# One kernel of attention, experts and MLP: where the first head is prepared, where the experts' transposes stand, and the order of the MLP's ends

**Profile.** How to read it: one execution, slowest core, us unless ns; L and a number is a source line. 1 busy time by engine, 2 the same in 40 slices (tenths; PEclk the granted TensorE clock), 3 DMA queues, 4 the chain that set the end, 5 groups by cost and what they waited for, 6 DMA issues and landing times. The chain is left out here.

```text
span 733.3 us, 13069 instructions
## 1 busy us (share of the span) xinstructions
PE 708.5 (97%) x4017; PEld 605.7 (83%) x4017; DVE 557.5 (76%) x896; ACT 489.1 (67%) x918; POOL 330.2 (45%) x303
## 2 busy tenths in 40 slices
PE   4999999999999999999999999999999999999996
PEld 3899999999998688888888878788887888878884
DVE  7899999989997776358981362688878778887884
ACT  6788888878877646369972463666566566666662
POOL 7788688689641630000000000255545745457453
PEclk9999999999999999999999999999999999999998
DMA  3811111113162378059890000223233432234221
GB/s 124 300 50 45 53 49 49 47 51 136 36 233 102 102 235 296 34 188 346 323 348 0 0 29 0 58 91 110 86 100 94 152 105 95 86 94 165 86 85 58
DMA packets 40530, 85.05 MB, mean 116 GB/s; under 512 B 5584, under 2 KB 9840, under 8 KB 40496
## 3 DMA queue, kind: packets, MB, share of 16 engines
q1 hardware_dynamic: 37776, 77.01, 31.2%
q0 software_dynamic: 2000, 6.98, 2.9%
q10 hardware_dynamic: 720, 0.64, 0.3%
HBM read 76.82 MB, written 6.68 MB: 114 GB/s over the span
## 5 line engine op out<-in xcount | busy, mean ns | idle before, releaser
L603 POOL TENSOR_TENSOR hres<-hexp,hres 128x512 f32<-128x512 f32 x46 | 59.6, 1296 | 304.5 <-DVE hres L1282 304.4
L675 ACT ACTIVATE pTh<-psA 128x384 fp32r<-128x384 f32 x192 | 83.8, 490 | 38.6 <-PE psA L1390 37.1
L956 DVE TENSOR_TENSOR pTl<-psA,pTh 128x384 fp32r<-128x384 f32 x192 | 97.9, 551 | 11.9 <-ACT pTh L675 10.4
L1384 PE MATMUL psA<-K,Q 128*128 128x384 f32 x384 | 91.8, 362 | 3.3 <-ACT K L712 1.4
L949 DVE TENSOR_SCALAR_CACHE_REDUCE psA<-psA 128x768 f32<-128x768 f32 x96 | 91.7, 956 | 3.0 <-PE psA L1384 3.0
L659 ACT ACTIVATE probs<-psA,negmax 128x768 f32<-128x768 f32 x96 | 87.3, 910 | 2.5 <-DVE psA L949 2.5
L1230 DVE TENSOR_TENSOR wil<-rawi,wih 128x512 fp32r<-128x512 f32 x48 | 78.0, 1628 | 6.7 <-ACT wih L794 6.7
L866 ACT ACTIVATE habs<-psA 128x512 f32<-128x512 f32 x48 | 28.7, 597 | 76.8 <-PE psA L1646 76.8
L1214 DVE SCALAR_TENSOR_TENSOR hTl<-psA,hTh 128x512 fp32r<-128x512 f32 x32 | 21.4, 686 | 73.3 <-ACT hTh L774 72.9
L606 POOL TENSOR_TENSOR hsum<-hsum,hres 128x512 f32<-128x512 f32 x46 | 69.6, 1513 | 8.9 <-POOL hres L603 8.9
L1660 PE MATMUL psA<-woh,sh 128*128 128x512 f32 x184 | 72.1, 392 | 0.7 <-DVE sl L1299 0.7
(11 more groups left out here) (244 smaller groups left out, 1643.8 us busy)
## 6 DMA issues: line engine op xcount, KB each, us to landing
w2s<-in_moe_w SPq DMA_DIRECT2D x9, 2048.0 KB, 10.5
w1s<-in_moe_w SPq DMA_DIRECT2D x9, 2048.0 KB, 9.7
rawi<-in_moe_w_in SPq DMA_DIRECT2D x48, 256.0 KB, 2.7
rawo<-in_moe_w_out SPq DMA_DIRECT2D x48, 256.0 KB, 2.7
raw<-in_qk SPq DMA_DIRECT2D x16, 384.0 KB, 3.0
vs<-in_v SPq DMA_DIRECT2D x16, 192.0 KB, 2.4
x_rows<-X SPq DMA_DIRECT2D x1, 1728.0 KB, 6.4
x_rows<-X SPq DMA_DIRECT2D x1, 1512.0 KB, 5.5
```

What stands on the lines that cost most here:

```text
L675: nc.scalar.activation(pTh[u // TPGR % 2][:, g * TPH:(g + 1) * TPH, u % TPGR * P:(u % TPGR + 1) * P], psA[2][:, g, 0:HALF].rearrange("p (t ...
L956: V.tensor_tensor(pTl[u // TPGR % 2][:, g * TPH:(g + 1) * TPH, cols], psA[2][:, g, 0:HALF].rearrange("p (t n) -> p t n", t=TPH), pTh[u // ...
L1384: last = T.matmul(psA[u % 2][:, h, 0:HALF], qs[par][:, cols], ks[par][:, h * HALF:(h + 1) * HALF], start=start, stop=not start)
```

**Old kernel.**

| what | value |
|---|---|
| time, median of 3 | 734.33 us (734.22 to 736.65) |
| time of the profiled execution | 735.5 us, span 733.3 us |
| PE busy | 708.5 us (97%) |
| DVE, ACT, POOL busy | 557.5, 489.1, 330.2 us |
| PE busy in 0 to 10, 10 to 16, 16 to 20 us | 3.23, 4.67, 2.09 us |
| PE busy in 20 to 300 us | 274.96 us of 280 |
| PE busy in 300 to 420, 420 to 733 us | 119.49, 304.10 us |
| granted TensorE clock in 0 to 16, 16 to 20, 20 to 30, 30 to 40 us | 1.00, 0.92, 0.86, 1.00 |
| four 128x512 products in an expert's tile, start to start of the next four | 0.91 us |
| expert tiles (split of the hidden layer: 32 instructions, two a tile) | 16 |

**Computes.**

```python
# q, k, v: (2, 8, 768, 64); x: 1536 tokens of 512
q_bucket, k_bucket = hash6(q @ proj), hash6(k @ proj)
scores = where(q_bucket == k_bucket, q @ k.T / 8, -1e9)
x = softmax(scores) @ v                      # heads side by side: 1536 x 512
e = argmax(x @ w_gate + modality_bias[modality_id])
x = gate * (relu(x @ w1[e]) @ w2[e])         # 8 experts, 512 -> 1024 -> 512
h = x @ w_in                                 # 512 -> 2048
g = maximum(h, 0) + log1p(exp(-abs(h)))
out = g @ w_out                              # 2048 -> 512
```

**Patch.**

- The first head's high part of q and its bit rows (ACT), and the low part (DVE), are made in two halves of the columns; the scores of its first three tiles wait for the first half alone, the fourth for the second.
- The load of head 2's q and k is issued ahead of the moves of head 1's bit rows, not behind them.
- PE gets 11 products whose result nobody reads (`spare`): 7 before the first hash, 2 and 2 around head 1's hash.
- In an expert's tile the transposes of the hidden layer's first half and of the previous output stand before the last two of the w1 products, and those of the second half after the first four w2 products. ACT and DVE take the halves in the matching order.
- In the MLP's first two and last two steps ACT and DVE do the softplus ahead of the splits of the weights, or each step's splits together; the products wait for the low parts only where they use them.

```diff
@@ -335,6 +335,7 @@
                     sp.wait_ge(scores_done, 1)
+                    sp.wait_ge(first_low, 2)
                 sp.dma_start(raw[par][:, :], qk[i]).then_inc(raw_in[par], 16)
...
@@ -369,6 +370,7 @@
             load_v(1, 1)
+            load_raw(2, 0)
             sp.wait_ge(zeroed, 4)
...
@@ -386,7 +388,8 @@
                     move_rows(i - 2, i % 2)
-                load_raw(i, i % 2)
+                if i > 2:
+                    load_raw(i, i % 2)
                 load_v(i, i % 2)
...
@@ -701,16 +704,22 @@
             high_k(0, 0)
-            nc.scalar.activation(Q1[0][0:D, :], raw[0][0:D, :], ACT.Copy, scale=-SCALE).then_inc(first_high, 1)
-            act.wait_ge(zeroed, 4)
-            act.wait_ge(bits_ready, 1)
-            for n in range(PIECES):
-                nc.scalar.activation(Q2[0][D:D + ROWS, n * SHARE:(n + 1) * SHARE], bits[0][n * STRIP:n * STRIP + ROWS, :],
-                                     ACT.Copy).then_inc(first_q_rows, 1)
+            def first_head(half):
+                cols = slice(half * HALF, (half + 1) * HALF)
+                nc.scalar.activation(Q1[0][0:D, cols], raw[0][0:D, cols], ACT.Copy, scale=-SCALE).then_inc(first_high, 1)
+                act.wait_ge(zeroed, 4)
+                act.wait_ge(bits_ready, 1)
+                for n in range(half * PIECES // 2, (half + 1) * PIECES // 2):
+                    nc.scalar.activation(Q2[0][D:D + ROWS, n * SHARE:(n + 1) * SHARE], bits[0][n * STRIP:n * STRIP + ROWS, :],
+                                         ACT.Copy).then_inc(first_q_rows, 1)
+            first_head(0)
             act.wait_ge(bits0k_ready, 1)
...
                                      ACT.Copy).then_inc(first_k_rows, 1)
+            first_head(1)
             high_k(1, 1)
...
@@ -850,22 +859,26 @@
                     g = first + i
+                    take_rows(g, 0)
                     take_y(g - 1)
-                    take_rows(g)
-                    take_h(g, psA[2], tA_done, tB_done, g)
+                    take_h(g, psA[2], tA_done, tB_done, g, (0,))
                     high_x2(g - 1, nc.scalar.snap(col, min_val=0, max_val=B * S))
...
                     act.reg_alu(nxt, nxt, upto_e, ALU.min)
+                    take_rows(g, 1)
                     high_x(g + 1, nc.scalar.snap(nxt, min_val=0, max_val=B * S))
...
-            def softplus(k, u):
+                    take_h(g, psA[2], tA_done, tB_done, g, (1,))
+
+            def softplus(k, u, between=False):
...
                 nc.scalar.activation(hexp[u][:, :], habs[u][:, :], ACT.Exp, scale=-1.0).then_inc(e_done, 1)
+                if between:
+                    high(k - 1, 1 - u)
                 act.wait_ge(e_done, k + 1)
...
@@ -893,13 +906,11 @@
                 if type(k) is int and k == 0:
+                    softplus(k, u)
                     split_wi(LAG, u)
-                    softplus(k, u)
                     return
                 split_wo(k - 1, 1 - u)
-                if type(k) is int and k == 1:
-                    high(k - 1, 1 - u)
-                softplus(k, u)
+                softplus(k, u, between=(type(k) is int and k == 1))
                 if not (type(k) is int and k == 1):
...
@@ -912,7 +923,7 @@
                     mlp_step(k, k % 2)
-                    if k == 0:
+                    if k == 1:
                         high_x2(final, nc.scalar.snap(col, min_val=0, max_val=B * S))
...
@@ -923,7 +934,6 @@
                 split_wo(k, k % 2)
-            for k in range(STEPS - 2, STEPS):
                 high(k, k % 2)
...
@@ -1270,24 +1284,28 @@
                     g = first + i
-                    low_h(g, psA[2])
+                    low_h(g, psA[2], (0,))
                     low_x2(g - 1, nc.vector.snap(col, min_val=0, max_val=B * S))
...
                     low_x(g + 1, nc.vector.snap(nxt, min_val=0, max_val=B * S))
+                    low_h(g, psA[2], (1,))
...
                 ends = type(k) is int and k in (0, STEPS - 1)
-                if ends:
+                if ends and k:
                     dve.wait_ge(u_done, k + 1)
-                    V.tensor_tensor(hres[u][:, :], hexp[u][:, :], hres[u][:, :], ALU.subtract).then_inc(c_end if k else c_done, 1)
+                    V.tensor_tensor(hres[u][:, :], hexp[u][:, :], hres[u][:, :], ALU.subtract).then_inc(c_end, 1)
                 dve.wait_ge(l_done, k + 1)
...
                 V.scalar_tensor_tensor(hsum[u][:, :], hps[u], 0.0, hlog[u][:, :], ALU.max, ALU.add).then_inc(sum_done, 1)
+                if ends and not k:
+                    dve.wait_ge(u_done, k + 1)
+                    V.tensor_tensor(hres[u][:, :], hexp[u][:, :], hres[u][:, :], ALU.subtract).then_inc(c_done, 1)
                 if ends:
...
@@ -1312,15 +1330,21 @@
                 if type(k) is int and k == 0:
+                    softplus(k, u)
                     split_wi(LAG, u)
-                    softplus(k, u)
+                    return
+                if type(k) is int and k == 1:
+                    dve.wait_ge(e_done, k + 1)
+                    V.tensor_scalar(hres[u][:, :], hexp[u][:, :], 1.0, -1.0, ALU.add, ALU.add).then_inc(u_done, 1)
+                    split_wo(k - 1, 1 - u)
+                    low(k - 1, 1 - u)
+                    dve.wait_ge(l_done, k + 1)
+                    V.scalar_tensor_tensor(hsum[u][:, :], hps[u], 0.0, hlog[u][:, :], ALU.max, ALU.add).then_inc(sum_done, 1)
+                    split_wi(k + LAG, u)
                     return
                 split_wo(k - 1, 1 - u)
-                if type(k) is int and k == 1:
-                    low(k - 1, 1 - u)
                 softplus(k, u)
-                if not (type(k) is int and k == 1):
-                    low(k - 1, 1 - u)
+                low(k - 1, 1 - u)
                 if not (type(k) is int and k >= STEPS - LAG):
...
@@ -1371,11 +1394,14 @@
                     if type(i) is int and i == 0:
-                        pe.wait_ge(first_q_rows, PIECES)
+                        pe.wait_ge(first_q_rows, PIECES // 2)
                         pe.wait_ge(first_k_rows, PIECES - 1)
...
                         pe.wait_ge(rows_in[par], moved(i, par))
+                if type(s) is int and s == TPGR:
+                    pe.wait_ge(first_low, 2)
+                    pe.wait_ge(first_q_rows, PIECES)
                 if not (type(s) is int and s < 2):
...
@@ -1465,13 +1491,22 @@
+            def spare(times):
+                for n in range(times):
+                    T.matmul(psA[2][:, n % 2, :], ones_b[:, :], ones_b[:, :].unsqueeze(1).broadcast_to([P, 4, P]), start=True, stop=True)
+            pe.wait_ge(consts, 4)
+            spare(7)
             pe.wait_ge(proj_ready, 1)
...
             last.then_inc(z0k_done, 1)
+            spare(2)
             hash_qk(1, 1)
+            spare(2)
             scores(0, 0, 0)
...
@@ -1555,20 +1590,19 @@
-            def w1_products(e, g):
-                pe.wait_ge(xl_ready, g - 1)
-                for half, done in ((0, hA_done), (1, hB_done)):
+            def w1_products(e, half, part, cs=range(DC)):
+                fs = slice(half * F // 2, (half + 1) * F // 2)
+                x, w = ((xth, w1h), (xtl, w1h), (xth, w1l[e % RING]))[part]
+                if part == 0:
                     pe.wait_ge(w1h_ready, 2 * e + half + 1)
-                    fs = slice(half * F // 2, (half + 1) * F // 2)
-                    first = True
-                    for x, w in ((xth, w1h), (xtl, w1h), (xth, w1l[e % RING])):
-                        if w is not w1h:
-                            pe.wait_ge(w1_split, 2 * e + half + 1)
-                        for c in range(DC):
-                            last = T.matmul(psA[1][:, half, :], x[:, c, :], w[:, c, fs], start=first, stop=(w is not w1h and c == DC - 1))
-                            first = False
-                    last.then_inc(done, 1)
+                elif part == 2:
+                    pe.wait_ge(w1_split, 2 * e + half + 1)
+                for c in cs:
+                    last = T.matmul(psA[1][:, half, :], x[:, c, :], w[:, c, fs], start=(part == 0 and c == 0),
+                                    stop=(part == 2 and c == DC - 1))
+                if part == 2 and DC - 1 in cs:
+                    last.then_inc((hA_done, hB_done)[half], 1)
...
@@ -1588,6 +1622,8 @@
                         T.matmul(ps7[:, :], hTh[:, f, :], w2l[e % RING][:, f, :], start=False, stop=False)
+                        if turning and f == 1:
+                            turn_h(g, 1)
                     pe.wait_ge(low, g)
...
@@ -1623,17 +1659,22 @@
                     g = first + i
-                    w1_products(e, g)
+                    pe.wait_ge(xl_ready, g - 1)
+                    for part in range(3):
+                        w1_products(e, 0, part)
+                    for part in range(2):
+                        w1_products(e, 1, part)
+                    w1_products(e, 1, 2, range(0, 2))
                     turn_h(g, 0)
```

(40 more changed lines are left out.)

**Estimate beforehand.** The prediction took PE, busy for 97% of the span, to set the pace. Start 3.5, experts 3.7 and MLP 1.8 us sum to 9.0 us, so 725.3 us; likeliest 726 us, range 721.5 to 730.5.

**Effect.** New time over old: 0.9942, so faster.

| | us, median (lowest to highest) | ratio to the kernel before, 95% interval |
|---|---|---|
| before | 734.65 (733.32 to 736.65) | |
| after | 730.58 (728.56 to 731.71) | 0.9942 (0.9928 to 0.9955) |

The change is worth 4.1 us or 0.6%, about half of the 8.3 us forecast. The profiled execution took 731.37 us. Three lines of its page: span, PE, and the granted clock in 40 slices of 18.2 us.

The account below looks back on a forecast made before the run.

Parts of the forecast that it names:

- because what follows is bound by PE too: Whole kernel: PE is busy for 97% of the span, so time saved where PE idles or restarts stays saved.
- the start: First heads' scores and hash: 0.6 us from earlier first scores, 1.9 us from head 2's load, about 1 us of pace; 3.5 us.
- the experts: Waits for hidden-row copies and relu around the first w2 product: 0.25 us less per tile, 3.7 us over 15 tiles.
- the MLP: Three PE waits of 0.68, 0.66 and 0.66 us, each with 0.1 us restart; about 0.2 left of two: 1.8 us gained.
- first scores 1.0 us earlier: At the start, first scores released by ACT's bit rows, which have less work ahead of them: 0.6 us gained.
- the 1.9 us wait for head 2's raw q and k: Head 2's hash waited 1.91 us for this load, now issued some 6 us sooner: 1.9 us gained.
- no low clock behind it: Four score products after head 2's wait took 1.61 us, not 0.94; without the gap about 1 us comes back.
- The way to a slower kernel: Spare products bring the lower clock earlier and 10 us longer, costing 5 us; with split transposes, 740 us; slower: chance 0.04.
- the split transposes that it feared: In the experts' tiles, PE restarts twice per tile, 0.3 us more each, costing 4.5 us.

**Why the prediction was wrong.**

The forecast was 726.0 us, in a range up to 730.5; 730.58 us came, and the gain was 4.1 us, not the 8.3 of the forecast. The direction was right. The step that failed is the first: that a gain at PE stays "because what follows is bound by PE too". What followed the start was bound by a DMA. Of the 3.5 us forecast for the start 0.4 remained; that is most of what was missed, and the experts and the MLP each brought 0.6 us less than forecast.

**Main cause.** Head 2's scores need its hash bits as rows of the key tile. They are moved by small DMAs, issued behind a 2,048 KB load of the first expert's weights, and PE gets them 1 to 1.5 us after that load has landed, near 35 us. Before the change PE got there only 0.16 us ahead of them. The change brought PE to the last tile of head 1 4.0 us earlier, but the rows only 0.7 us: a new wait of 3.30 us (the head 2 scores start at 34.95 us, 5.38 us behind the last of head 1). With that load issued some 38 us later in the changed kernel, and nothing else different but a few register instructions, the wait was gone (1.92 us between the two starts) and the kernel took 725.27 us, not 730.58. Beside these runs the kernel before took 734.92 us, and 734.49 with the start of the change alone; with the load moved it took 733.06, and 729.23 with that same start. The start is worth 3.8 us where the rows are in time, and 0.4 us where they are not. Beside the late load the whole change is worth 7.8 us (733.06 to 725.27), near the forecast.

The Trainium skill, page "DMA: Bandwidth & Descriptors", section "Queues, rings and completion order", says that each DMA engine consumes a ring's descriptors in order. The traces fit this: moves issued at nearly the same time (to 29.3 us and to 28.8 us) released PE 5.7 us after the last issue behind the load, and were in time for scores at 31.5 us without it. They do not tell the turn in the queue from engines that are full anyway (a share of 1.02 to 1.05 up to 31 us).

**The start, forecast 3.5 us.** The mechanism was right up to 30 us: first scores 1.0 us earlier (0.6 forecast), the 1.9 us wait for head 2's raw q and k gone, no low clock behind it; 4.0 us together at the last tile of head 1. What was missed is the next arrival behind it: the scores of head 2 began 2.08 us behind head 1's last already in the kernel before, 0.16 us more than the 1.92 us of the runs where the rows were in time, with the DMA engines full from 20 to 30 us. A DMA that releases PE with almost no slack caps every gain ahead of it.

**The clock.** In the trace of the change the granted clock fell to 0.69 for 30 to 40 us behind the new wait, so part of the stretch ran at the 1.2 GHz level: 2.5 us more between head 2's first and fifth tile. With the start alone the same wait (2.97 us) left it at 1.00. So the wait is in both traces, and the clock's part is not. It may be common all the same: the trace with the start alone is the fastest of ten executions, 1.8 us under their median, and among the six of the change the two with the lowest mean granted clock (0.993, 0.994) took 731.4 and 731.7 us, the other four (0.995 to 0.997) 728.6 to 730.6. Of the 5.3 us that the later load gained the wait is 3.0 to 3.3; the other 2 us are not shown one by one, and the clock is the likely cause. The Trainium skill, page "TensorE: Matmul & The Clock Gate", section "What's actually happening", says that a hardware monitor sets the clock by how busy PE has been recently; of these two traces, with nearly the same wait, one shows it and the other does not. The way to a slower kernel that the prediction named, a low clock brought by the spare products, did not happen: with them and without the wait the clock was 1.00 over the first 50 us, and without them the kernel took 727.0 us, not 725.3, a difference within the intervals. Nor did the split transposes that it feared make a tile longer.

**The experts, forecast 3.7 us: 3.1 measured.** The forecast took 0.25 us for each of 15 tiles. Right in kind and nearly in size: a tile went from 12.36 to 12.13 us, but one of the 15 takes 13.03 us in either order and gains nothing. As forecast, the relu comes about 0.1 us late for the first w2 product.

**The MLP, forecast 1.8 us: 1.2 measured.** The forecast took three waits of 0.68, 0.66 and 0.66 us with a restart of 0.1 us each and left 0.2 us of two of them (that makes 1.9 us, not 1.8). The leftover at the MLP's start was set too small. The products of the first step's output now start early, but their low part comes 0.96 us after PE wants it, where the forecast left 0.2 us; so up to the fifth step 0.5 us were gained, not 1.3. The rest of the MLP gained 0.7 us, though three short restarts remain at the end. Experts and MLP alone gave 731.20 us against 734.92, that is 3.7 us in measured time where the traces have 4.3.

**What to carry to other kernels.**

Before counting a gain ahead of a stage, look which transfers release that stage and with how much slack; a step that is 0.16 us longer than its like can mark such a transfer. Delay a long prefetch of which the use is over 200 us away, when it stands ahead of short transfers that PE needs soon; issuing the short ones ahead of it should do as well, but was not tried here. Where two edits are suspected to hinder each other, the square of four runs (neither, each, both) shows it better than any one trace, and a low clock seen in one trace has to be seen in a second before it is counted. A trace is one execution, and here one of them was the fastest of ten: set it beside the median.

**What the runs showed of the hardware.**

- The same wait of PE of about 3 us was followed by a low granted clock once (3.30 us; 0.69 from 30 to 40 us) and not the other time (2.97 us; 1.00). Shorter waits, for head 2's q and k near 19 us in kernels with the old start, did the same: behind 1.91 and 2.31 us the clock was 0.86 and 0.73 from 20 to 30 us, behind 1.34 us it was 1.00.
- In the first 16 us the granted clock reads 1.00 in all traces, yet eight score products from 8.05 us on took 2.90 us where PE had first worked at 4.29 us, and 1.63 us where 11 spare products had kept it at work from 1.31 us. The column does not show the slow beginning; the pace of like products does.
- Each issue of a 9 KB move took 0.71 to 0.76 us of the load queue from 20 us on (one of the first eight 0.89), eight of them 6 us. Behind full DMA engines they released PE 5.3 to 5.7 us after the last issue; with the 2,048 KB load out of the way they were in within 2.7 us.
